# Expert 0's first slot filled from batch 1 alone and worked between the last routing steps

**Profile.** The page is one execution under the profiler, slowest core; times in us unless marked ns, Lnnn a source line. Parts: engine busy times, 40 slices in busy tenths (PEclk is TensorE's granted clock), DMA queues, the critical chain, the costliest instruction groups (busy, mean ns, idle before and its releaser), DMA issues.

```text
span 595.7 us, 10156 instructions
## 1 busy us (share of the span) xinstructions
PE 574.6 (96%) x3722; PEld 503.2 (84%) x3723; DVE 219.7 (37%) x432; ACT 213.6 (36%) x399; POOL 205.3 (34%) x175
## 2 busy tenths in 40 slices
PE   6999999999999999999999999998999999999993
PEld 5578788989999888999999988887878888888882
DVE  3496434555447221125522323246590023600000
ACT  4476433445445110223222242230233334434341
POOL 4426251223566100112233133000275455553542
PEclk9999999999999999999999999997899999999998
DMA  9999932211532300021221035000663114211110
GB/s 213 180 210 234 199 92 54 56 37 36 177 113 65 90 35 35 19 72 35 72 71 36 2 142 176 19 35 19 225 218 106 53 35 158 72 35 53 37 54 19
DMA packets 86714, 53.44 MB, mean 90 GB/s; under 512 B 46479, under 2 KB 77199, under 8 KB 86672
## 3 DMA queue, kind: packets, MB, share of 16 engines
q1 hardware_dynamic: 84352, 45.52, 30.3%
q0 software_dynamic: 2320, 7.34, 3.7%
HBM read 46.56 MB, written 6.55 MB: 89 GB/s over the span
## 4 chain that ended last, share of the span: by engine, by line
PE 92%; DVE 3%; issue 1%; DMA 1%; SPq 1%; ACT 1%; POOL 0%; POOLq 0%; DVEq 0%; ACTq 0%
PE ps L860 12%; PE ps L862 11%; PE ps L861 11%; PE ps L1068 8%; PE ps L1070 8%; PE ps L1069 8%; PE ps L876 6%; PE ps L878 6%; PE ps L877 5%; PE ps L772 2%; PE ps L811 2%; PE ps L764 2%; PE ps L837 2%; PE ps L1091 2%; PE ps L904 2%; PE ps L787 2%
## 5 line engine op out<-in xcount | busy, mean ns | idle before, releaser
L860 PE MATMUL ps<-xTh,wh 128*128 128x384 f32 x384 | 132.9, 346 | 0.0
L862 PE MATMUL ps<-xTh,wl 128*128 128x384 f32 x384 | 128.8, 335 | 0.0
L861 PE MATMUL ps<-xTl,wh 128*128 128x384 f32 x384 | 128.5, 335 | 0.0
L651 POOL TENSOR_TENSOR wl<-wraw,wh 128x1024 fp32r<-128x1024 f32 x24 | 58.8, 2454 | 183.2 <-ACT wh L1206 183.2
L860 PEld LDWEIGHTS ps<-xTh,wh 128*128 128x128 f32 x384 | 72.1, 188 | 2.5 <-issue 2.0
L861 PEld LDWEIGHTS ps<-xTl,wh 128*128 128x128 f32 x384 | 72.2, 188 | 0.0
L862 PEld LDWEIGHTS ps<-xTh,wl 128*128 128x128 f32 x384 | 72.1, 188 | 0.0
L1219 ACT ACTIVATE th<-ps 128x384 f32<-128x384 f32 x48 | 23.6, 492 | 114.5 <-PE ps L862 114.5
L876 PE MATMUL ps<-woh,ah 128*128 128x512 f32 x144 | 57.2, 397 | 0.6 <-DVE acts L1499 0.6
L1490 DVE SCALAR_TENSOR_TENSOR u<-th,ps 128x384 f32<-128x384 f32 x48 | 26.6, 553 | 80.8 <-ACT th L1219 80.8
L878 PE MATMUL ps<-woh,al 128*128 128x512 f32 x144 | 56.2, 390 | 0.0
(11 more groups left out here) (194 smaller groups left out, 905.4 us busy)
## 6 DMA issues: line engine op xcount, KB each, us to landing
staged<-in_moe_w SPq DMA_DIRECT2D x24, 512.0 KB, 4.1
wraw<-in_moe_w_gate SPq DMA_DIRECT2D x24, 256.0 KB, 3.1
wraw<-in_moe_w_val SPq DMA_DIRECT2D x24, 256.0 KB, 3.4
vw<-in_v SPq DMA_DIRECT2D x20, 192.0 KB, 5.3
kraw<-in_k SPq DMA_DIRECT2D x12, 256.0 KB, 4.9
qraw<-in_q SPq DMA_DIRECT2D x12, 256.0 KB, 5.7
vraw<-in_v SPq DMA_DIRECT2D x6, 512.0 KB, 7.0
woraw<-in_moe_w_out SPq DMA_DIRECT2D x12, 256.0 KB, 4.5
```

What stands on the lines that cost most here:

```text
L651: pool.tensor_tensor(wl[:, r, :, :], wraw[:, r, :, :], wh[:, r, :, :].bitcast(F32), ALU.subtract)\
L860: pe.matmul(o, wh[:, n % 2, part, col], xTh[b][:, t, tok], start=(t == 0), stop=False)
L861: pe.matmul(o, wh[:, n % 2, part, col], xTl[b][:, t, tok], start=False, stop=False)
L862: mm = pe.matmul(o, wl[:, n % 2, part, col], xTh[b][:, t, tok], start=False, stop=(t == KT - 1))
```

**Starting point.**

- device time, median of 3 runs: 596.22 us (594.64 to 596.3)
- profiled execution: 597.54 us, span 595.7 us
- mean granted clock: 0.988
- busy: PE, PE weight loads, DVE, ACT, POOL: 96%, 84%, 37%, 36%, 34%
- chain that ended last: PE 92%, DVE 3%, issue, DMA, SP queue and ACT 1% each
- granted clock 404 to 409.5, 409.5 to 423.4, 423.4 to 433.2 us: 0.85, 0.69, 1.00

**Reference program.**

```python
# attention: B=2 batches, 8 heads, 768 tokens, head size 64; keys within 15 positions,
# plus one key (max) and one value (mean) for each block of 32
attn_out = _attn_ref(q, k, v)
x = attn_out.transpose(0, 2, 1, 3).reshape(B * S, H * D)      # 1536 x 512
# gated layer, hidden width 1536
g = x @ w_gate
x = (g / (1 + exp(-g)) * (x @ w_val)) @ w_out
# mixture of 8 experts, one expert for each token, hidden width 1024
logits = x @ r_gate
e_idx = argmax(logits, axis=1)
gate_w = softmax(logits)[n, e_idx]
eom = 1 / (1 + exp(-(x @ r_scale)))
for e in range(8):
    mask = e_idx == e
    h = maximum(x[mask] @ w1[e], 0)
    out[mask] = gate_w[mask] * eom[mask, e] * (h @ w2[e])
```

**Modification.** SLOTS goes from 19 to 20. A thirteenth column of one-hot rows, `oh[:, NT, 0]`, holds padding: as many ones as expert 0 lacks of 128 tokens in batch 1. It is counted between the batches, so that expert 0's tokens of batch 2 begin at rank 128 or later. The first slot is selected (`slot_first`), gathered (POOL), turned (`turn_first`) and split beside the gates of batch 2. `count_groups` moves into the last projection. The two products of slot 0 (`first_hidden`, `first_results`) stand among the routing steps of the last tile in place of `keep_warm`; the products that give each slot its scale move behind `turn_hidden(0)`, and the first gather behind the routing is slot 1's.

```diff
--- before.py
+++ after.py
@@ -93,7 +93,9 @@
 
     FK = FE // P
     HB = FE // BANK
-    SLOTS = NT + E - 1
+
+
+    SLOTS = NT + E
     SCOLS = SLOTS + SLOTS % 2
     W1E, W2E = KT * FE, FK * DM
     assert W1E == W2E
...
@@ -631,7 +644,7 @@
                           allow_small_or_imprecise_dtypes=True).then_inc(r_built, 1)
             pool.wait_ge(r_built, 9)
 
-            pool.memset(thr[:, 0, 0:1], -1.0).then_inc(r_built, 1)
+            pool.memset(oh[:, NT, :], 0.0).then_inc(r_built, 1)
             pool.affine_select(out=upper[:, :], in_=upper[:, :], compare_op=ALU.is_gt, fill=0.0,
                                base=0, pattern=[[1, P]], channel_multiplier=-1).then_inc(r_built, 1)
             pool.affine_select(out=before[:, :, :], in_=before[:, :, :], compare_op=ALU.is_gt, fill=0.0,
@@ -693,6 +706,12 @@
                 low_wo(m)
             for n in range(FT, B * FT):
                 low_w(n)
+                if n == FT + 7:
+                    pool.wait_ge(x2_stored, 16 * TPB)
+                    pool.wait_ge(gidx_first_done, 1)
+                    pool.indirect_dma_start(xs_first[:, :], None, x2_rows[0:S, :],
+                                            bass.IndirectOffsetOnAxis(ap=gidx_first[:, 0:1], axis=0))\
+                        .then_inc(xs_first_in, 16)
 
             for m in range(PIECES1):
                 pool.wait_ge(e_high, m + 1)
@@ -700,7 +719,8 @@
                                    ALU.subtract).then_inc(e_split, 1)
 
             def gather(t):
-                need(pool, xs_turned, t - 1)
+                if t > 2:
+                    pool.wait_ge(xs_turned, t - 1)
                 pool.indirect_dma_start(xs[:, t % 2, :], None, x2_rows,
                                         bass.IndirectOffsetOnAxis(ap=gidx[:, t:t + 1], axis=0))\
                     .then_inc(xs_in[t % 2], 16)
@@ -725,12 +745,12 @@
 
             pool.wait_ge(x2_stored, 16 * NT)
             pool.wait_ge(slot_done, 1)
-            gather(0)
             gather(1)
-            pool.wait_ge(xs_turned, 1)
+            low_hidden(0)
             gather(2)
             pool.wait_ge(tab_done, 1)
             slots = pool.value_load(counts[0:1, 1:2], min_val=NT, max_val=SLOTS)
+            gather(3)
 
             def slot_step(t):
                 if t < SLOTS - 1:
...
@@ -918,6 +939,40 @@
                     mm = pe.matmul(ps[:, RANK_B[i], (t + 1 - lo) * E:(hi - lo) * E], ones[:, :],
                                    oh[:, t:t + 1, :].to_broadcast([P, hi - 1 - t, E]), start=False, stop=(t == hi - 2))
                 return mm
+
+            def count_first():
+
+                for t in range(TPB):
+                    mm = pe.matmul(ps[:, RANK_B[0], TPB * E:(TPB + 1) * E], ones[:, :], oh[:, t, :],
+                                   start=(t == 0), stop=(t == TPB - 1))
+                return mm
+
+            def count_groups():
+                lo, hi = ROUTES[1]
+                pe.wait_ge(oh_done, 2)
+                for t in range(lo):
+                    count(1, t, hi - lo, start=(t == 0))
+                count(1, NT, hi - lo)
+                ranks_within(1).then_inc(rank_done, 1)
+                for t in range(hi):
+                    count(2, t, 2, start=(t == 0))
+                count(2, NT, 2)
+
+            def slot_first():
+
+                pe.wait_ge(ohlo_done, 1)
+                pe.wait_ge(sel_first_done, 1)
+                pe.wait_ge(x2_out, TPB)
+                for t in range(TPB):
+                    mm = pe.matmul(ps[:, X2_B[0], 0:2], ohlo[:, t, :], sel_first[:, t, :],
+                                   start=(t == 0), stop=(t == TPB - 1))
+                mm.then_inc(slot_first_done, 1)
+
+            def turn_first():
+                pe.wait_ge(xs_first_in, 16)
+                for c in range(KT):
+                    mm = pe.transpose(ps[:, X2_B[1], c * P:(c + 1) * P], xs_first[:, c * P:(c + 1) * P], ident[:, :])
+                mm.then_inc(xs_turned, 1)
 
             pe.wait_ge(ident_built, 2)
             keep_warm(PV_B, 6)
@@ -1011,26 +1066,61 @@
                 if i == TPB + 1:
                     pe.wait_ge(r_built, R_CONSTS)
                     pe.wait_ge(oh_done, 1)
-                    ranks_within(0, start=True).then_inc(rank_done, 1)
+                    ranks_within(0, start=True)
+                    count_first().then_inc(rank_done, 1)
+                if i == TPB + 4:
+                    slot_first()
+                if i == TPB + 9:
+                    turn_first()
             pe.wait_ge(a_done, STEPS)
             project(TPB)
             for t in range(TPB + 1, NT):
-                project(t, ((FT // 3 - 1, lambda: turn_x2(t - 1)), (2 * FT // 3 - 1, lambda: logits(t - 1))))
-
-            lo, hi = ROUTES[1]
-            pe.wait_ge(oh_done, 2)
-            for t in range(lo):
-                count(1, t, hi - lo, start=(t == 0))
-            ranks_within(1).then_inc(rank_done, 1)
-            for t in range(hi):
-                count(2, t, 2, start=(t == 0))
+                project(t, ((FT // 3 - 1, lambda: turn_x2(t - 1)), (2 * FT // 3 - 1, lambda: logits(t - 1)),
+                            (FT - 2, lambda: count_groups() if t == NT - 1 else None)))
+
+
+            FIRST_H, FIRST_Y = HB * KT * 3, FK * 3
+
+            def first_hidden(lo, hi):
+
+                for i in range(lo, hi):
+                    m, c, part = i // (3 * KT), i // 3 % KT, i % 3
+                    if i == 0:
+                        pe.wait_ge(e_split, PIECES1)
+                        pe.wait_ge(xs_split, 1)
+                    if i == 3 * KT:
+                        pe.wait_ge(x2_out, NT)
+                    w = W1P[0] // 4 + (W1E if part == 1 else 0) + c * FE + m * BANK
+                    mm = pe.matmul(ps[:, H_B + HB - 1 - m, :], (xsTl_first if part == 2 else xsTh_first)[:, c, :],
+                                   arena[:, w:w + BANK], start=(i % (3 * KT) == 0), stop=(i % (3 * KT) == 3 * KT - 1))
+                    if i % (3 * KT) == 3 * KT - 1:
+                        mm.then_inc(h_done, 1)
+
+            def first_results(lo, hi):
+                for i in range(lo, hi):
+                    c, part = i // 3, i % 3
+                    if i == 0:
+                        pe.wait_ge(e_split, PIECES)
+                    if i % (FIRST_Y // HB) == 0:
+                        pe.wait_ge(h_split, i // (FIRST_Y // HB) + 1)
+                    w = W2P[0] // 4 + (W2E if part == 1 else 0) + c * DM
+                    mm = pe.matmul(ps[:, Y_B, :], (hsTl if part == 2 else hsTh)[:, c, :], arena[:, w:w + BANK],
+                                   start=(i == 0), stop=(i == FIRST_Y - 1))
+                    if i == FIRST_Y // HB - 1:
+                        mm.then_inc(y_half, 1)
+                    if i == FIRST_Y - 1:
+                        mm.then_inc(y_done, 1)
+
+            first_hidden(0, 3)
             turn_x2(NT - 1)
+            first_hidden(3, 6)
             logits(NT - 1)
+            first_hidden(6, 11)
             pe.wait_ge(oh_done, 3)
             pe.matmul(ps[:, RANK_B[2], 0:E], upper[:, :], oh[:, NT - 1, :], start=False, stop=False)
             pe.matmul(ps[:, RANK_B[2], E:2 * E], ones[:, :], oh[:, NT - 1, :], start=False, stop=True)\
                 .then_inc(rank_done, 1)
-            keep_warm(KEEP_B, 12)
+            first_hidden(11, FIRST_H)
 
             pe.wait_ge(ohlo_done, len(ROUTES))
             pe.wait_ge(sel_done, 1)
...
@@ -1109,35 +1197,41 @@
 
             def slot_step(t, r_next):
 
-                first, last = (isinstance(t, int) and t == at for at in (0, SLOTS - 1))
                 hidden(t)
-                if not last:
+                if not (isinstance(t, int) and t == SLOTS - 1):
                     turn_rows(t + 1, r_next)
-                if first:
-                    turn_hidden(t)
-                else:
-                    results(t - 1, between=lambda: turn_hidden(t))
-
-            keep_warm(KEEP_B, 11)
-            turn_rows(0, 0)
-            keep_warm(KEEP_B, 5)
+                results(t - 1, between=lambda: turn_hidden(t))
+
+            turn_hidden(0)
+            pe.wait_ge(sel_done, 2)
+            for t in range(NT):
+                mm = pe.matmul(ps[:, SCALE_B, 0:2 * SCOLS], ohlo[:, t, :],
+                               sel[:, t, :, :].rearrange("p a s -> p (a s)"), start=(t == 0), stop=(t == NT - 1))
+            mm.then_inc(slots_done, 1)
+
+            first_results(0, 10)
+            turn_rows(1, 1)
+            first_results(10, 16)
             pe.wait_ge(tab_done, 1)
+            hidden(1)
+            turn_rows(2, 0)
             slots = pe.value_load(counts[0:1, 1:2], min_val=NT, max_val=SLOTS)
             last = pe.value_load(counts[0:1, 2:3], min_val=NT - 1, max_val=SLOTS - 1)
-            slot_step(0, 1)
-            keep_warm(KEEP_B, 7)
-            with pe.Fori(0, NT // 2 - 1) as j:
+            first_results(16, FIRST_Y)
+            turn_hidden(1)
```

(109 more changed lines are left out.)

**After the run.** Faster: a run takes 1.3% less time than it did.

The changed kernel takes 589.9 us, median of 5 runs (587.07 to 591.0), against 596.3 us for the kernel before, also 5 runs (594.64 to 597.65). The ratio is 0.987 with a 95% interval of 0.9841 to 0.99: faster by 1.3%, give or take 0.3%. The plain medians give 1.1%.

A forecast was written before the change was run, and what follows sets the result against it. TensorE was taken to set the end, running without a gap in the expert slots. One slot step saved and the additions gave 596.2 - 12.3 + 3.3 = 587.2 us; predicted 587 us, range 583.5 to 593.

The forecast's parts named there:

- The main cause: Handover: expert 0's first slot is worked there on rows gathered during the gates, so later slots move up, -12.3 us.
- Whether expert 0 has 128 tokens in batch 1: Condition of the gain; otherwise slot 0 is all padding, a fourteenth slot appears, 599.5 us; slower had chance 0.16.
- Additions ahead of the handover, +1.5 to 2 us: In the gapless gates: slot 0's early selection, counts and row transposes add +1.5 to +2 us.
- Hidden products ahead of the rank products, +0.5: In the handover: early hidden products stand ahead of the rank products and cost +0.5 us.
- The warm-up goes, 0 give or take 1.5: In the handover: 5.47 us of warm-up replaced by hidden products of about the same length, 0 give or take 1.5 us.
- Ten result products ahead of slot 1's transposes, +1: In the handover: ten result products, waiting for POOL's split of hidden rows, stand ahead of slot 1's transposes, +1 us.

**Why the prediction was near, and which steps of it missed.**

I forecast 587 us (583.5 to 593); 589.9 was measured. The main cause was forecast: one whole slot of the expert stage is worked in the handover, the stretch between the last projection and the slots in which TensorE had only waits and products without use. In the profiled pair, slot 2 starts at 435.69 us where slot 1 started at 433.16, 2.53 us later, while a slot takes 12.30 us; the spans differ by 595.7 - 586.3 = 9.4 us. With the early rows kept but slot 0's products put behind the routing the kernel took 594.78 us against 597.57 before on that chip (ratio 0.9941 instead of 0.987): the early rows and the work in place of warm-up between the routing steps each bring about half. Below, "hidden(1)" is the start of slot 1's products with w1 (slot 0's in the kernel before), and the table rows are DVE's last rows of the routing, from which each slot's weights are found.

- **Whether expert 0 has 128 tokens in batch 1.** No row showed it and I put the odds on yes. Right as far as the time goes: 12 slots remain behind slot 0, 13 in all as before, so no slot was added. That does not show 128 tokens: a first slot partly of padding can leave the number of slots as it was, and no row counts the tokens.
- **Additions ahead of the handover, +1.5 to 2 us.** Right: the last tile's transposes start at 407.53 instead of 405.61, +1.92. The first projection behind the gates starts 1.20 us later (349.58 instead of 348.38), of which selection and transposes take 0.95, and the counts that moved into the last projection delay it by a further 0.6 (the product behind them starts 0.86 us after the one ahead, where 0.23 is usual). The last 0.3 us or so are not accounted for.
- **Hidden products ahead of the rank products, +0.5.** Missed: 0. The rank products start 3.57 us behind the last transposes, 3.64 before; the hidden products fit in TensorE's waits for DVE and ACT.
- **The warm-up goes, 0 give or take 1.5.** Missed: -1.96 us. The slot products start 6.87 us behind the last transposes instead of 8.83. I read 5.47 us for the warm-up products and did not ask at which clock: the granted clock was 0.50 there, they outlasted DVE's selection rows by 2 us, and the slot products queued behind them. With hidden products in their place the clock stayed at 1.00 up to 418, and the slot products started 0.14 us behind the selection rows.
- **Ten result products ahead of slot 1's transposes, +1.** Missed, too small by 1.7: +2.7 us (the transposes stand 9.57 us behind the slot products instead of 6.85). TensorE idles 1.50 us for POOL's split of slot 0's hidden rows, and then the ten products take 4.6 us instead of 2.3, since the granted clock is 0.50 from 418.0 to 424.9 us. With the transposes put first they came 3.3 us sooner.
- **What the prediction did not have: a second limit right behind the first.** With the transposes first, hidden(1) came only 1.5 us sooner; with only four of slot 0's 24 result products the time was 591.43 us, no better. In those two runs, and in one with six products without use ahead of the result products, hidden(1) starts 1.84 to 1.85 us after the last table row, though slot 1's split rows were ready about 1.0 us ahead of it. DVE's table rows end 15.76 us behind the last transposes, 14.83 before, because one of them took 2.42 us instead of 0.31: it overlaps POOL's split of slot 0's hidden rows (418.15 to 420.65) and ends 0.19 us after it. With that split cut to 4 of 128 columns the row took 0.32 us and the tables were 1.9 us earlier.
- **And a third.** With four result products TensorE stood idle 2.05 us ahead of slot 2 for POOL's split of that slot's rows, and 1.03 us with the six products without use. So what is taken off ahead of hidden(1) is in part waited for there.

The mechanism of the gain held, but the sum came near in part by luck: the warm-up term was 1.96 us too dear and the result products 1.7 us too cheap, and these misses nearly cancel. In the profiled pair 2.53 us were paid where I had 3.3: +1.92, -1.96 and +2.72 up to the transposes, then +0.24 up to hidden(1) and -0.39 from there to the next slot. The medians show less gain (6.4 us, or 7.8 by the ratio) than that pair. The runs of the changed kernel spread over 4 us of span with mean clocks of 0.985 to 0.994, and the profiles of this kernel and of its variants show three places where the clock falls in one and not in another: the first 20 us (0.50 from about 9 to 15 us in the run with four result products, 1.00 in the changed kernel), the handover and the last results. That this spread is what parts the medians from the pair is likely but was not measured run by run. What makes the clock fall at 418 us is also open. It is not the idle: with 0.33 us of it instead of 1.50 the clock fell too, and in the kernel before it fell at 418.1 with TensorE busy throughout. In both kernels of the pair TensorE did only products of 20 and 40 columns and transposes from 414.4 to 418, but six products of 512 columns behind the same work were followed by clock 1.00 in one profile (six in 1.64 us) and met 0.50 in another, which also had the table rows moved (2.79 us). The Trainium skill, TensorE: Matmul & The Clock Gate, section "The HAM clock gate", says of the rise to the full clock that its moment varies from run to run, since it depends on where in a free-running window the first product lands. No run here tests this for the fall: those two profiles are of two kernels. That the five runs of the changed kernel have mean clocks from 0.985 to 0.994 agrees with a clock that varies between runs of one kernel.

**What to carry to other kernels.**

When a serial stretch leaves the main engine idle, look for the piece of the next stage whose inputs can be fixed earlier, even by a slightly different assignment of work (here: first slot from batch 1 alone); here it won 9.4 of its 12.30 us in the profiled pair and 6.4 us by the medians. Price work in such a stretch at the clock granted there, and count warm-up products as work too: these, at half clock, delayed the real ones by 2 us. Before moving one wait, find the next: here, starting slot 1's row transposes 3.3 us sooner brought its products only 1.5 us sooner, and slot 2 no sooner.

**What the runs showed of the hardware.**

- In the changed kernel a DVE row of 160 elements with two inputs took 2.42 us beside two POOL subtractions, and 0.32 us when these were cut to 4 of 128 columns. With the table rows moved ahead, one with one input of 20 elements took 3.06 us, 0.17 usually. Each ended just behind POOL (420.84 against 420.65; 420.82 against 420.78). The first started beside the first of the two subtractions and was held through both. The second started at 417.76, ahead of the subtractions (418.25), while POOL's gather (417.28 to 418.24) still ran; in the kernel before, a table row beside a gather (419.15, 0.38 us) ended with it too, at 419.53. The Trainium skill, SBUF — State Buffer, section "SBUF: two separate sides", says that the port pair shared by the two engines is an exclusive lock held for the whole instruction, and that a DVE operation takes part with two inputs in SBUF or in a mode that uses both ports; the row with two inputs agrees, and no row shows the mode of the one with one input.
- From the end of the last table row to the first product that reads its slot's weights through registers loaded from the tables, TensorE needed 1.84 to 1.85 us in three kernels (slot 1's transposes put first, four of 24 result products, six products without use).
- Products of 512 columns followed each other by 0.23 us at granted clock 1.00 and by 0.43 us at 0.50.
- Leaving out 20 of slot 0's 24 result products did not speed the kernel up (591.43 us): slot 1's products with w1 began at half clock and needed 7.5 us for what takes 5.6 us.
